# Attention turns by row halves of TensorE, with a PSUM bank for each half

## The edit

Every turn of q, k and alpha goes by twelve transposes of 64 rows instead of six of 128. The rows 0 to 63 of a chunk and the rows 64 to 127 are turned by the two row halves of TensorE, and each half writes to a PSUM bank of its own. For q and k the products that read the turned values then take 64 tokens from one bank and 64 from the other in turn. Alpha is loaded so that the first half of the sequence lies on partitions 0 to 63 and the second on 64 to 127; each bank then holds one half of the sequence in order, and the transfers of alpha are four for each pair instead of two. k back goes by a transpose of 48 rows for each head and chunk, with a bank for each head, and ktok is laid out by head. Some waits of TensorE become instructions of their own. First alpha, first k and first q (of pair 0) are turned as before.

```diff
--- before.py
+++ after.py
@@ -142,7 +142,7 @@
         qp = sb("qp", [P, 2, S])
         kp = sb("kp", [P, S])
         bstep = sb("bstep", [P, 2, D, NC])
-        ktok = sb("ktok", [P, NC, ROWS])
+        ktok = sb("ktok", [P, 2, NC, D])
         st = sb("st", [P, D, NC])
         yout = solu[:, 0:S]
         junk = sb("junk", [P, NC * ROWS], mybir.dt.bfloat16)
@@ -211,6 +211,10 @@
         def stage1(n):
             return not isinstance(n, int) or n < NPAIR
 
+        def a_landed(eng, o, i):
+
+            eng.wait_ge(a_loaded[o], i * 64 + (64 if o else 32))
+
         def q_landed(eng, n, o, i):
 
             if i_is(n, 1):
@@ -222,6 +226,10 @@
 
             return (j ^ z) * HB
 
+        def ktok_cols(j, c, wide):
+
+            return ktok[:].rearrange("p j c d -> p (j c d)")[:, (j * NC + c) * D:(j * NC + c) * D + wide]
+
         def v_cols(o, j, c, wide):
 
             return vin[:, o].rearrange("p j c d -> p (j c d)")[:, (j * NC + c) * D:(j * NC + c) * D + wide]
@@ -229,6 +237,13 @@
         def halves(t):
 
             return t.rearrange("p (z t) -> p z t", z=2)
+
+        def turned(t):
+
+            return t[0:ROWS, :, 0:HS].rearrange("p r (c t) -> p c r t", t=HB)
+
+        def by_chunk(t):
+            return t.rearrange("p (c r t) -> p c r t", r=2, t=HB)
 
     def first_alpha(queue, j):
 
@@ -246,6 +261,16 @@
                     src.rearrange("b h (c p) d -> p (b h c) d", p=P)[:, bass.ds(n * (2 * NC) + j * NC + start, end - start), :],
                 ).then_inc(done, 16)
 
+        def load_alpha(n, slot):
+
+            for j in range(2):
+                for z in range(2):
+                    nc.sync.dma_start(
+                        ain[z * HB:(z + 1) * HB, slot, :, j * HB:j * HB + D],
+                        alpha.rearrange("b h (z c p) d -> z p (b h) c d", z=2, p=HB)[z][:, bass.ds(n * 2 + j, 1)]
+                        .rearrange("p o c d -> p (o c) d"),
+                    ).then_inc(a_loaded[slot], 16)
+
         def load_v(n, o):
             nc.sync.dma_start(
                 vin[:, o].rearrange("p j c d -> p (j c) d"),
@@ -265,7 +290,7 @@
             first_alpha(nc.sync, 0)
             load_heads(kin[:], k, 0, k_loaded)
             load_heads(qin[:, 0], q, 0, q_loaded[0])
-            load_heads(ain[:, 1], alpha, 1, a_loaded[1])
+            load_alpha(1, 1)
             load_heads(qin[:, 1], q, 1, q_loaded[1])
             load_v(0, 0)
 
@@ -278,7 +303,7 @@
             if stage1(n + 1):
                 wait_alone(sp, a_turned, n * 2, carrier)
                 wait_alone(sp, range_seen, n, carrier)
-                load_heads(ain[:, 1 - o], alpha, n + 1, a_loaded[1 - o])
+                load_alpha(n + 1, 1 - o)
             if i_is(n, NPAIR - 1):
                 wait_alone(sp, att_stored, (NPAIR - 3) * 64, carrier)
             if not isinstance(n, int) or n >= 2:
@@ -338,6 +363,15 @@
                                          src[:, c, :], ident[:])
                 if c % each == each - 1:
                     mm.then_inc(done, 1)
+
+        def turn_rows(src, out, done, each_row=False):
+
+            for c in range(NC):
+                for r in range(2):
+                    rows = slice(r * HB, (r + 1) * HB)
+                    mm = nc.tensor.transpose(out[0:ROWS, r, c * HB:(c + 1) * HB], src[rows, c, :], ident[rows, rows])
+                    if c == NC - 1 and (r == 1 or each_row):
+                        mm.then_inc(done, 1)
 
         def attention_products(p, chunks):
 
@@ -388,9 +422,9 @@
             pe.wait_ge(b_first_ready, 1)
             turn(qin[:, 0], ring, q_turned)
             keep_busy(4)
-            pe.wait_ge(a_loaded[1], 32)
+            a_landed(pe, 1, 0)
             pe.wait_ge(rec_done, 1)
-            turn(ain[:, 1], turn_aq, a_turned, CPH)
+            turn_rows(ain[:, 1], turn_aq, a_turned, True)
             keep_busy(5)
             pe.wait_ge(g_loaded, 16)
             nc.tensor.transpose(y[:, 1, 0:g_rows], att[0:g_rows, 0, 0, :], ident[0:g_rows, 0:g_rows]).then_inc(g_turned, 1)
@@ -404,8 +438,9 @@
             wait(pe, att_ready, m * 2)
             attention_products(p, range(4))
             for c in range(NC):
-                mm = nc.tensor.transpose(turn_k[:, c // CPH, (c % CPH) * ROWS:(c % CPH + 1) * ROWS],
-                                         kp[0:ROWS, c * P:(c + 1) * P], ident[0:ROWS, 0:ROWS])
+                for j in range(2):
+                    rows = slice(j * HB, j * HB + D)
+                    mm = nc.tensor.transpose(turn_k[:, j, c * D:(c + 1) * D], kp[rows, c * P:(c + 1) * P], ident[rows, rows])
             mm.then_inc(kt_turned, 1)
             if i_is(n, NPAIR):
                 pe.wait_ge(w_lo, over.w_pieces)
@@ -414,7 +449,8 @@
             if stage1(n):
                 pe.wait_ge(b_ready, n + 1)
                 q_landed(pe, n, o, i)
-                turn(qin[:, o], turn_aq, q_turned)
+                pe.sem_inc(carrier, 1)
+                turn_rows(qin[:, o], turn_aq, q_turned)
             pe.wait_ge(att_ready, n * 2 - 1)
             attention_products(p, range(4, NC))
             pe.wait_ge(ktok_ready, n)
@@ -427,15 +463,15 @@
                 for j in range(2):
                     wide = HB if j == 0 else D
                     mm = nc.tensor.matmul(y[j * HB:j * HB + wide, 1, 0:D * NC].rearrange("p (e c) -> p e c", c=NC)[:, :, c],
-                                          ktok[:, c, j * HB:j * HB + wide], v_cols(p, j, c, D),
+                                          ktok_cols(j, c, wide), v_cols(p, j, c, D),
                                           start=True, stop=True)
             mm.then_inc(m_done, 1)
             if i_is(n, NPAIR):
                 pe.wait_ge(rec_done, NPAIR)
                 first_h(nc, over, 1).then_inc(over.h_ready, 1)
             if stage1(n):
-                pe.wait_ge(k_loaded, n * 32 + 32)
-                turn(kin[:], turn_k, k_turned)
+                wait_alone(pe, k_loaded, n * 32 + 32, carrier)
+                turn_rows(kin[:], turn_k, k_turned)
             for c in range(CPH):
                 within(p, c)
             pe.wait_ge(st_ready, n)
@@ -447,9 +483,9 @@
                 mm = before(p, c)
             mm.then_inc(y_done, 1)
             if stage1(n + 1):
-                pe.wait_ge(a_loaded[1 - o], (i + o + 1) * 32)
-                pe.wait_ge(rec_done, n + 1)
-                turn(ain[:, 1 - o], turn_aq, a_turned, CPH)
+                a_landed(pe, 1 - o, i + o)
+                wait_alone(pe, rec_done, n + 1, carrier)
+                turn_rows(ain[:, 1 - o], turn_aq, a_turned, True)
         first()
         iterations(pe, body)
 
@@ -511,13 +547,13 @@
                 squares_of_v(n, p, i + o)
             if stage1(n):
 
-                act.wait_ge(a_loaded[o], (i + 1) * 32)
+                a_landed(act, o, i)
                 wait(act, range_seen if i_is(n, 1) else vsq_seen, n if i_is(n, 1) else m)
                 nc.scalar.activation(junk[:, 0:NC * ROWS], ain[:, o].rearrange("p c d -> p (c d)"), ACT.Exp,
                                      scale=STEEP, accum_out=seen[:, 1, bass.ds(n, 1)]).then_inc(range_seen, 1)
             act.wait_ge(kt_turned, n)
             wait(act, m_done, m)
-            nc.scalar.activation(ktok[:].rearrange("p (z c) d -> p z (c d)", z=2), turn_k[:, :, 0:CPH * ROWS],
+            nc.scalar.activation(ktok[:].rearrange("p j c d -> p j (c d)"), turn_k[:, :, 0:NC * D],
                                  ACT.Copy).then_inc(ktok_ready, 1)
             if stage1(n):
 
@@ -629,7 +665,7 @@
             if stage1(n):
                 dve.wait_ge(b_ready, n + 1)
                 dve.wait_ge(q_turned, n + 1)
-                nc.vector.tensor_tensor(halves(qp[0:ROWS, o, :]), turn_aq[0:ROWS, :, 0:HS], halves(bp[0:ROWS, :]),
+                nc.vector.tensor_tensor(by_chunk(qp[0:ROWS, o, :]), turned(turn_aq), by_chunk(bp[0:ROWS, :]),
                                         ALU.mult).then_inc(qp_ready, 1)
             dve.wait_ge(att_done, n * 2)
             mask(4, NC)
@@ -650,7 +686,7 @@
                                                in1=turn_aq[0:ROWS, :, 0:HS], op0=ALU.subtract, op1=ALU.mult).then_inc(rec_done, 1)
                 dve.wait_ge(k_turned, n + 1)
                 dve.wait_ge(rec_done, n + 1)
-                nc.vector.tensor_tensor(halves(kp[0:ROWS, :]), turn_k[0:ROWS, :, 0:HS], halves(rec[0:ROWS, :]),
+                nc.vector.tensor_tensor(by_chunk(kp[0:ROWS, :]), turned(turn_k), by_chunk(rec[0:ROWS, :]),
                                         ALU.mult).then_inc(kp_ready, 1)
 
         def tally_bounds():
```

## The program it belongs to

```python
def _attn_ref(q, k, v, alpha):
    state = zeros((B, H, D, D))
    for t in range(S):
        state = alpha[:, :, t, :, None] * state + einsum('bhd,bhe->bhde', k[:, :, t], v[:, :, t])
        y[:, :, t] = einsum('bhd,bhde->bhe', q[:, :, t], state)
```

## The kernel as it stood

| | |
|---|---|
| time, median of 3 runs | 795.7 us (795.24 to 796.79) |
| span of the profiled execution | 793.1 us |
| TensorE, matmuls | 773.0 us busy, 97% |
| VectorE | 687.9 us, 87% |
| ScalarE | 593.6 us, 75% |
| GpSimd | 303.9 us, 38% |
| granted TensorE clock | full in all 40 slices |
| DMA engines, mean busy share | nine tenths or more in the first seven of 40 slices, two tenths or less behind them |

### Its profile

One profiled execution on the slowest core, in us unless ns is written; L12 is line 12 of the kernel. 1 busy time (PEld: TensorE's weight loads), 2 busy tenths in 40 slices (PEclk: granted clock), 3 DMA queues, 4 the chain that ended last, 5 costly groups with the idle time before them and its releaser, 6 DMA issues.

```text
span 793.1 us, 16323 instructions
## 1 busy us (share of the span) xinstructions
PE 773.0 (97%) x5403; PEld 720.6 (91%) x5403; DVE 687.9 (87%) x1251; ACT 593.6 (75%) x1214; POOL 303.9 (38%) x406
## 2 busy tenths in 40 slices
PE   8999999999999999999999999999999999999998
PEld 6777777898889999999999999999999999999988
DVE  7999999899998898889888988898889888988853
ACT  6787787788887787778777877787778777877643
POOL 4989998122233232323232323232323233322311
PEclk9999999999999999999999999999999999999999
DMA  9999999200000100010001000100000000000000
GB/s 202 223 245 260 242 239 261 62 1 0 31 1 3 40 11 10 3 40 10 10 2 37 10 10 4 36 10 10 7 33 10 10 8 2 12 11 11 1 21 31
DMA packets 93559, 42.97 MB, mean 54 GB/s; under 512 B 80648, under 2 KB 90448, under 8 KB 93520
## 3 DMA queue, kind: packets, MB, share of 16 engines
q1 hardware_dynamic: 88128, 28.77, 15.0%
q0 software_dynamic: 4592, 13.58, 5.9%
q10 hardware_dynamic: 800, 0.15, 0.1%
HBM read 33.04 MB, written 9.44 MB: 54 GB/s over the span
## 4 chain that ended last, share of the span: by engine, by line
PE 65%; DVE 19%; ACT 9%; issue 5%; ACTq 1%; POOL 0%; DVEq 0%; POOLq 0%
PE h_ps L1204 17%; PE acc_ps L1231 16%; PE y_ps L1187 12%; PE z_ps L1249 11%; DVE work L1525 2%; PE chunks_ring L347 2%; DVE rec L1517 2%; DVE den L1513 2%; DVE chunks_kp L653 2%; DVE chunks_err L646 2%; DVE chunks_rec L649 2%; PE z_ps L1259 2%; DVE den L1423 1%; ACT rec L1280 1%; ACT g_hi L1354 1%
## 5 line engine op out<-in xcount | busy, mean ns | idle before, releaser
L1410 POOL TENSOR_TENSOR g_lo<-work,g_hi 128x384 fp32r<-128x384 f32 x128 | 130.7, 1021 | 397.3 <-ACT g_hi L1354 397.3
L1204 PE MATMUL h_ps<-x,w 128*128 (+1 forms) x1134 | 223.0, 340 | 3.6 <-DVE work L1428 2.4
L1231 PE MATMUL acc_ps<-g_hi,w 128*128 128x384 f32 x768 | 218.3, 338 | 0.0
L1204 PEld LDWEIGHTS h_ps<-x,w 128*128 128x128 f32 x1134 | 198.9, 188 | 9.9 <-DVE work L1428 6.6
L1231 PEld LDWEIGHTS acc_ps<-g_hi,w 128*128 128x128 f32 x768 | 141.2, 188 | 0.3 <-POOL g_lo L1410 0.3
L1333 ACT ACTIVATE h<-h_ps 128x384 f32<-128x384 f32 x126 | 60.7, 482 | 95.3 <-PE h_ps L1204 95.3
L1231 PE MATMUL acc_ps<-g_lo,w 128*128 128x384 f32 x384 | 129.6, 338 | 0.0
L1423 DVE SCALAR_TENSOR_TENSOR den<-h,ncoef,den 128x384 f32<-128x384 f32 x128 | 78.6, 614 | 39.0 <-ACT den L1335 37.6
L1249 PE MATMUL z_ps<-w,x 128*128 128x512 f32 x396 | 99.8, 396 | 2.8 <-DVE lnT L1535 2.8
L1187 PE MATMUL y_ps<-w,lnT 128*128 128x384 f32 x528 | 99.9, 338 | 0.0
L1354 ACT ACTIVATE g_hi<-work 128x384 fp32r<-128x384 f32 x128 | 68.0, 532 | 41.0 <-DVE work L1525 37.8
(11 more groups left out here) (169 smaller groups left out, 1126.5 us busy)
## 6 DMA issues: line engine op xcount, KB each, us to landing
chunks_kin<-in_k_dram SPq DMA_DIRECT2D x32, 144.0 KB, 3.8
chunks_vin<-in_v_dram SPq DMA_DIRECT2D x16, 288.0 KB, 4.8
wstage<-in_moe_w_in_dram POOLq DMA_DIRECT2D x9, 512.0 KB, 4.8
attention_out<-solu SPq DMA_DIRECT2D x64, 72.0 KB, 3.5
out_dram<-ysb SPq DMA_DIRECT2D x24, 192.0 KB, 1.8
work<-in_alpha_dram SPq DMA_DIRECT2D x30, 144.0 KB, 4.1
chunks_qin<-in_q_dram POOLq DMA_DIRECT2D x28, 144.0 KB, 5.0
x<-attention_out SPq DMA_DIRECT2D x7, 576.0 KB, 4.0
```

Source lines behind the costliest of these rows:

```text
L1204: mm = nc.tensor.matmul(h_ps[:, s % 2, 0:TT], w1[:, wz, kc, s * P:(s + 1) * P], xs[:, xz, kc, :], start=(n == 0), stop=(n == 3 * KC - 1))
L1231: mm = nc.tensor.matmul(acc_ps[:, dc, 0:TT], w2[:, wz, f, dc * P:(dc + 1) * P], rhs, start=(f == 0 and n == 0), stop=(f == FC1 - 1 and n = ...
L1410: nc.gpsimd.tensor_tensor(g_lo[:, 1 - o, :], gate[:, 1 - o, :], g_hi[:, 1 - o, :].bitcast(F32), ALU.subtract).then_inc(glo_done, 1)
```

## On the chip

New time over old: 1.0181, so slower.

The changed kernel takes 809.8 us (median of 5 runs, 808.2 to 811.1), the kernel before 795.6 us beside it: a ratio of 1.0181, with a 95% interval of 1.0170 to 1.0192. It is 14.2 us slower, where 794.4 us was forecast.

The account below looks back on a forecast made before the run. VectorE was taken to bound the attention stage. From 795.7 us, 1.7 us gained before err and 0.4 us added for PSUM reads gave 794.4 us, between 792.4 and 796.6.

Parts of the forecast that it names:

- VectorE sets the pace of the stage: Attention stage: VectorE busy 18.86 of 20 us, a pair about 8.6 us; TensorE time counts only where VectorE waits for it.
- Twelve short transposes: TensorE's turns: twelve transposes estimated at 0.45 us where six took 0.79; four turns save about 1.4 us a pair.
- The gain: VectorE's product err: k back 0.34 us sooner removes its wait; 1.7 us of 2.3 us idle over fourteen pairs.
- Reading PSUM in runs of 64 elements from two banks: VectorE's products qp and kp: same 768 elements a row, read from alternating banks; 0.4 us allowed in all.
- The step that failed: Alpha's four transfers: about 1 us more SyncE issuing a pair; asked for some 8 us ahead, alpha should arrive in time.
- The strongest way to a slower kernel: Later alpha issues delay stores by 1 us, then ScalarE's copy, ktok and state scan: 0.2 us a pair, about 798 us.
- the clock would stay at 1.00: Attention stage: the prediction read TensorE's granted clock as full and gave no term for a fall.

## Looking back

### Why the prediction was wrong

The main cause of the slower kernel is the loading of alpha, not its turning. Alpha goes by four transfers of 64 partitions a pair instead of two of 128, all issued by SyncE, and SyncE is left without slack. The kernel before with these four transfers and nothing else changed took 810.3 us, as much as the whole change (809.8). With two of the four issued by ScalarE instead, it took 798.0 us. In the profile of the 810.3 us kernel SyncE needed 7.7 to 8.2 us to issue for a pair where no issue was held up for long, and such pairs still took 8.6 us, as before; but when an issue was held up, k, v or the stores came late, and five pairs took 9.5 to 12.5 us.

A second loss lies beneath the first and shows once that one is taken away: with all turns by row halves TensorE's granted clock falls to 0.5 in stretches. The changed kernel with two of the four transfers issued by ScalarE still took 804.9 us, at a mean clock of 0.974 to 0.983, where transfers of the same shape, issued the same way, with the old turns gave 798.0 us at 0.997 to 1.000. What one stretch costs was measured: two kernels with the same TensorE instructions up to 15.7 us met different clocks from 13 us on, and the one at 0.5, for some 7 us, was 1.1 us later at the next kp. A mean clock of 0.977 over 804 us amounts to 37 us at half clock, so my estimate from that stretch is about 6 us, of the 6.9 us between 804.9 and 798.0. That the clock makes this difference is argued in this way and not shown by a run that changes nothing else. The losses of the two causes do not add up (the changed kernel is no slower than the old one with its transfers); probably a pair that waits for SyncE hides part of what a slower TensorE costs, and in the 810.3 us kernel late transfers brought low clock of their own (0.51 from 36 to 40 us).

- VectorE sets the pace of the stage, and the idle time that counts is before VectorE: right as a reading of the kernel before, where it was busy for 18.86 of 20 us. It stopped being true after the change, when a pair took 9.59 us in the mean instead of 8.59 and SyncE issued without a pause.
- Twelve short transposes were estimated at 0.45 us, from 24 products of 48 columns in 0.90 us. They took 0.52 us for k back and 0.55 us for q, k and alpha at full clock, so four turns save about 1.2 us of TensorE instead of 1.4. At the low clock a turn took 0.89 us, as long as the old one at full clock (0.86 or 0.87).
- The gain, that k back comes sooner and three quarters of the 2.3 us of idle time before err go, was right in its mechanism and too small: with alpha alone loaded and turned as before this idle time was 0.0, and pairs at full clock took 8.32 us instead of 8.59, which over fourteen pairs would be 3.8 us and not 1.7. (Of the 2.3 us only 1.2 were put down to ScalarE in the row read, so the estimate of 1.7 did not follow from it.) The time of that kernel was nevertheless 797.5 us, level with the kernel before (ratio 0.9989 to 1.003). In its profile the running product waited 7.4 us for the turn of alpha, mostly in stretches of low clock, and longest in two pairs where k had landed late as well.
- Reading PSUM in runs of 64 elements from two banks was priced at 0.4 us. It cost nothing: the product qp took 949 ns on average after and 955 before.
- The step that failed is "which costs SyncE about 1 us more of issuing a pair; alpha is asked for some 8 us ahead of its use, so it should still arrive in time". I took the price of an issue from the old shape. An issue with 64 partitions took 612 ns against 376, and four cost 3.05 us a pair against 0.96 for two: 2.1 us more, twice my price, and in the sum of the time I put it at nothing. The issues of k behind them stretched too, from a median of 412 to 1058 ns. And I looked only at whether alpha would be in time, where the store of the output, k and v stand in the same queue: ScalarE's copy waited 30.0 us for stores, 4.8 before.
- The strongest way to a slower kernel was named as stores late, the copy late, ktok late, the scan late, and priced at 0.2 us a pair and 798 us. That path was taken: the idle time before the scan rose from 1.8 to 5.0 us and that before err, which stands behind it, from 2.3 to 4.2. But it was less than half of the idle time that the change added. The largest part, 6.5 us before the running product of alpha, came by ways that the prediction does not have: k late, so that TensorE stood still for up to 2.5 us, and the low clock. All together it was 1.0 us a pair. To see it coming, the sum of SyncE's issues had to be set against the 8.6 us of a pair: before it was at work on a pair for 5.7 us, and the longest single issue of alpha already took 1.6 us.
- That the clock would stay at 1.00 was taken for granted. It did not: over the whole attention stage the windows of 20 us show 0.83 to 1.00. The first fall came between 13 and 14 us, after the short turn of k back and a pause of 0.61 us in which TensorE waited for VectorE, not for a transfer. In a kernel with the same TensorE instructions up to 15.7 us and the same pause the clock did not fall there; TensorE had stood still for 0.81 us before 9.13 us in the changed kernel, and not in that one.

The Trainium skill, "DMA: Bandwidth & Descriptors", section "Rules for kernel authors", advises against two transfers to disjoint partition halves and for one of 128 partitions, because the halves share the same DMA engines. The runs bear the advice out, and put a price on it: 7.9 us between four transfers by partition halves (810.3 us) and four by chunks with all 128 partitions (802.4 us). The cost here was another than that of shared DMA engines: the same halves, two of them issued by ScalarE, gave 798.0 us.

What stays open is what makes TensorE's clock fall more often with the half-row turns. The instructions alone do not settle it, as the same ones met both clocks; the pauses ahead of them, which differed, may. Turning k and alpha twice raised TensorE's busy time in the window from 100 to 120 us from 15.92 to 17.31 us, and the clock there was 0.84 instead of 0.91; a filler of full products at places where nothing waits for them was not tried.

### What to carry to other kernels

Before a transfer is split, add up the issuing engine's time for one round of the loop, with a row of the new shape if there is one, and compare it with the round; ask then who else stands in that queue. An engine's work that is made shorter off the path wins nothing, and in TensorE's case it may cost the clock that the work on the path needs: 0.974 to 0.983 with the short turns, 0.997 to 1.000 with the old ones. Where a queue of issues is full, move some to an engine that waits anyway: two of four alpha transfers on ScalarE were worth 12.3 us.

### What the runs showed of the hardware

- A transfer of 64 partitions by 6 runs of 192 bytes took 598 ns or more to issue, one of 128 partitions by 6 runs 372 ns or more, with twice the bytes, and one of 128 partitions by 3 runs also 372 ns. ScalarE needs as long as SyncE for the 64 partitions (606 ns or more). Between these it is not the bytes or the number of runs that makes an issue long; a store of 48 partitions by one run of 1,536 bytes each took 314 ns or more, so few partitions alone do not make it long either.
- In a queue whose transfers follow close on one another, an unchanged issue can take several times its shortest time: k's had a median of 1058 ns and a shortest of 373 ns.
- Twelve TensorE transposes of 64 rows, on the two row halves in turn, took 0.55 us at full clock, six of 128 rows 0.86 us.
- TensorE's granted clock, full in the kernel before, fell to 0.5 in stretches (1.2 GHz instead of 2.4) in the kernels with short transposes, and also with the old turns where TensorE had stood still for late transfers (0.51 from 36 to 40 us, after and during a pause of 2.06 us). In the changed kernel it fell between 13 and 14 us, after the twelve transposes of k back and a pause of 0.61 us, and was back at full by 21 us; another kernel with the same instructions there, and without a pause of 0.81 us some 4 us earlier, kept 1.00. At 0.5, 24 products took 1.51 us instead of 0.90.
